# Eighth attention projection issued at unit 7 instead of unit 3

**Trace summary.** The page is one execution under the profiler, slowest core; times in us unless marked ns, Lnnn a source line. Parts: engine busy times, 40 slices in busy tenths (PEclk is TensorE's granted clock), DMA queues, the critical chain, the costliest instruction groups (busy, mean ns, idle before and its releaser), DMA issues.

```text
span 416.0 us, 9668 instructions
## 1 busy us (share of the span) xinstructions
PE 403.0 (97%) x3276; PEld 358.1 (86%) x3277; DVE 253.0 (61%) x501; ACT 230.0 (55%) x505; POOL 79.8 (19%) x101
## 2 busy tenths in 40 slices
PE   6999998999999999999999999999999999999996
PEld 5887886898989898989999898899877889988785
DVE  1677778896646557484746464546877432687750
ACT  4876786353636455464646363344766552476643
POOL 1012115110000101010000002710687200044330
PEclk9999999999999999999999999999999999999999
DMA  8969788688786767677767931724100040220004
GB/s 272 380 190 307 237 318 308 251 307 293 250 302 246 262 233 262 215 275 226 260 211 258 328 131 52 222 80 114 39 2 2 2 152 1 76 76 0 0 0 151
DMA packets 31992, 75.82 MB, mean 182 GB/s; under 512 B 3822, under 2 KB 4078, under 8 KB 31966
## 3 DMA queue, kind: packets, MB, share of 16 engines
q1 hardware_dynamic: 25422, 57.07, 40.5%
q0 software_dynamic: 4080, 14.16, 10.2%
q10 hardware_dynamic: 2464, 4.27, 2.8%
HBM read 56.41 MB, written 15.93 MB: 174 GB/s over the span
## 4 chain that ended last, share of the span: by engine, by line
PE 84%; DVE 6%; ACT 3%; DMA 3%; issue 3%; SPq 1%; ACTq 0%; POOL 0%; DVEq 0%; POOLq 0%
PE bank L1427 7%; PE bank L1432 7%; PE bank L1425 7%; PE bank L1446 7%; PE bank L1448 7%; PE bank L1447 7%; PE bank L1558 5%; PE bank L1541 4%; PE bank L1521 3%; PE bank L1494 3%; PE bank L1493 3%; PE bank L1495 3%; PE bank L1525 3%; PE bank L1399 2%; PE bank L1305 2%
## 5 line engine op out<-in xcount | busy, mean ns | idle before, releaser
L1021 DVE TENSOR_TENSOR w2l<-raw,w2h 128x1024 fp32r<-128x1024 f32 x32 | 37.2, 1221 | 39.6 <-ACT w2h L663 37.9
L1425 PE MATMUL bank<-xh,w1h 128*128 128x240 f32 x256 | 57.7, 273 | 0.8 <-ACT w2h L663 0.8
L1427 PE MATMUL bank<-xl,w1h 128*128 128x240 f32 x256 | 57.6, 275 | 0.0
L663 ACT ACTIVATE w2h<-raw 128x1024 fp32r<-128x1024 f32 x32 | 31.6, 1050 | 46.3 <-PE bank L1448 45.8
L1446 PE MATMUL bank<-w2h,hh 128*128 128x512 f32 x128 | 50.7, 396 | 0.0
L591 POOL TENSOR_SCALAR att<-att,stat,mixw 128x128 f32<-128x128 f32 (+5 forms) x48 | 34.0, 715 | 84.2 <-DVE stat L1205 84.1
L1425 PEld LDWEIGHTS bank<-xh,w1h 128*128 128x128 f32 x256 | 48.8, 190 | 1.4 <-DVE xl L1027 1.2
L1448 PE MATMUL bank<-w2h,hl 128*128 128x512 f32 x128 | 50.0, 391 | 0.0
L1447 PE MATMUL bank<-w2l,hh 128*128 128x512 f32 x128 | 49.9, 390 | 0.0
L1427 PEld LDWEIGHTS bank<-xl,w1h 128*128 128x128 f32 x256 | 48.6, 190 | 0.3
L796 ACT ACTIVATE att<-bank,stat 128x128 f32<-128x128 f32 (+5 forms) x48 | 30.4, 633 | 13.3 <-DVE stat L1196 12.3
(11 more groups left out here) (186 smaller groups left out, 876.8 us busy)
## 6 DMA issues: line engine op xcount, KB each, us to landing
raw<-in_w SPq DMA_DIRECT2D x64, 512.0 KB, 5.6
xr<-tokens_by_expert POOLq DMA_DIRECT2D x8, 512.0 KB, 4.0
tokens_by_expert<-zero POOLq DMA_DIRECT2D x7, 512.0 KB, 5.4
kt_in<-in_kT SPq DMA_DIRECT2D x12, 256.0 KB, 4.5
q_in<-in_qT SPq DMA_DIRECT2D x12, 256.0 KB, 3.6
out<-osb SPq DMA_DIRECT2D x12, 256.0 KB, 2.0
v_in<-in_vR SPq DMA_DIRECT2D x11, 256.0 KB, 3.9
k_in<-in_kR SPq DMA_DIRECT2D x10, 256.0 KB, 4.9
```

The lines of the kernel that those rows point to most:

```text
L663: act.activation(dst, source[:, q, :], ACT.Copy).then_inc(w_hi, 1)
L1021: dve.tensor_tensor(part(low), source[:, q, :], part(high).bitcast(F32), ALU.subtract).then_inc(w_lo, 1)
L1425: pe.matmul(to, w1h[:, dc, at], xh[:, dc, 0:TILE], start=(dc == 0 and fb % 2 == 0), stop=False, skip_group_check=True)
L1427: pe.matmul(to, w1h[:, dc, at], xl[:, dc, 0:TILE], start=False, stop=False, skip_group_check=True)
```

**Old kernel.**

- median of 3 runs: 418.0 us (417.87 to 419.96)
- profiled execution: time, span: 417.59 us, 416.0 us
- TensorE busy: 403.0 us, 97%
- VectorE busy: 253.0 us, 61%
- ScalarE busy: 230.0 us, 55%
- GpSimd busy: 79.8 us, 19%
- share of the chain that ended last: TensorE 84%, VectorE 6%, ScalarE 3%, DMA 3%
- granted TensorE clock: 1.0 of full speed

**Reference program.**

```python
def _moe2_ref(x, w_gate, wq, wk, wv, wo):          # x: 2 x 768 x 512, E = 4, Hd = 64, K = 2
    ...                                            # w: softmax over the two largest gates of a token
    for e in range(E):
        q = x @ wq[e]
        k = x @ wk[e]
        v = x @ wv[e]
        scores = scale * (q @ k.transpose(0, 2, 1))
        scores = np.where(causal, -1000000000.0, scores)
        scores = scores - scores.max(-1, keepdims=True)
        a = np.exp(scores)
        a /= a.sum(-1, keepdims=True) + 1e-09
        ye = a @ v @ wo[e]
        ...                                        # out += w * ye where e was chosen
```

**Modification.**

`PROJECT_AT` holds the unit at which TensorE issues projections 4 to 7 and ScalarE writes their high parts (-1: before unit 0). Its last entry goes from 3 to 7. `LOW_AT`, by which VectorE writes the low parts, stays as it is. On TensorE the 12 products of projection 7 now stand behind the scores of unit 7 and not behind those of unit 3; on ScalarE the two 64x384 activations stand behind the exponential of unit 7 and not behind that of unit 3.

```diff
@@ -310,7 +310,7 @@
         UNITS = E2 * C
         QB_ORDER = (0, 1, 2, 3, 4, 5)
         EARLY = 1
-        PROJECT_AT = (-1, -1, 1, 3)
+        PROJECT_AT = (-1, -1, 1, 7)
         LOW_AT = (-1, -1, 3, 9)
         RECIP_AT, RECIP_FIRST = 2, 2
```

**Predicted.** TensorE was taken as the bound over the whole kernel, but not at the start of a pass. 2.10 - 0.15 = 1.95 us a pass, 3.9 us for two, less perhaps a tenth or two, gave 421.8 us (range 420.0 to 423.2).

**Effect.** The edit cost 0.96% of the run time.

| | before | after |
|---|---|---|
| median of 10 runs each | 418.16 us (417.5 to 419.96) | 422.17 us (421.67 to 423.16) |
| ratio, with 95% interval | | 1.0096 (1.0082 to 1.0109) |
| span of the profiled execution | 416.0 us | 420.6 us |
| TensorE busy | 403.0 us, 97% | 403.9 us, 96% |
| share of the chain on TensorE / VectorE / ScalarE | 84% / 6% / 3% | 81% / 6% / 3% |

A forecast was written before the change was run, and what follows sets the result against it.

The forecast's parts named there:

- What the freed place is worth: Units 4 to 7: without projection 7's products the chain to the weighted values moves forward by only about 0.15 us.
- What it costs at unit 7: At unit 7, where TensorE is nearly always fed, the moved products cost their full 2.10 us in each pass.
- a later gap that closes: After the moves of both passes are summed: perhaps a tenth or two of a us less than 3.9 us.
- ScalarE's activations: Units 3 and 7: ScalarE's two activations, about 1 us, fall beside products and cost nothing at either place.
- The way to the other side: Units between 3 and 7 follow TensorE, win back 2.10 us; time stays 418.0 us (chance of within 0.5%: 0.14).

**Why the prediction was right.**

**The main cause.** A unit is one expert's scores for one block of 128 queries, and a pass runs 24 of them. Early in each pass, between units 3 and 7, a chain through VectorE and ScalarE holds the first weighted values back, and TensorE's other work leaves about 2 us of that time empty; projection 7's 12 products had filled it for almost nothing. At unit 7, where the change puts them, TensorE is the bound and they cost their 2.10 us. Two runs show both halves: with the 12 products issued at unit 3 in addition to unit 7 the kernel took 422.33 us, as much as the changed kernel's 422.17 us; with 11 of the 12 left out at unit 7 it took 418.47 us, as much as the kernel before the change, 418.55 us on that chip.

**What the freed place is worth.** The prediction said that without the products the chain to the first weighted values gains only about 0.15 us, because VectorE's row maximum of unit 4 had waited only 0.16 us for TensorE. From the scores of unit 2 to those of unit 7 the kernel before took 5.39 us and the changed one 5.26 us (second pass 5.37 and 5.26): 0.13 and 0.11 us. In the trace of the changed kernel TensorE waits 0.67 us for GpSimd, 0.67 us for VectorE and 0.31 us for ScalarE there. By these rows that is 1.65 us and not the 1.97 us that the distances give (2.10 - 0.13). Taken from start to start, the same three gaps are 0.82, 0.83 and 0.26 us longer than before the change, 1.91 us: the shown ends are modelled (a product is shown with 0.34 us where the next starts after 0.175 us), and the distance between starts is the safer measure. The chain that ended last agrees: in this stretch it ran through projection 7's products before, and through VectorE's row maxima, reciprocals and low part of projection 6 after.

**What it costs at unit 7.** Forecast was the full 2.10 us, so 1.95 us for a pass. From unit 2 to unit 8 the kernel before took 6.21 us, the changed one 8.19 us: 1.98 us, and 1.99 us in the second pass, 3.97 us together beside 4.01 us by the medians. The forecast of 3.8 us in all had 0.1 us taken off for a later gap that closes; none did, since the lag was still 1.99 us at unit 12 and 2.01 us at unit 23, in the second pass even 2.11 us. The waits behind unit 8 are between instructions that all start from TensorE's scores, so they move with them.

**ScalarE's activations.** They were said to cost nothing at either place. Moved alone, with the products left at unit 3, they gave 418.74 us, 0.2 us over the kernel before by the medians (ratio 1.0017, 1.0001 to 1.0034): they delay the exponential of unit 8 and with it the scores of unit 10, which take its bank, by 0.34 us; at unit 23 the first pass was 0.16 us late and the second 0.37 us. So "nothing" was slightly wrong. Beside the moved products they cost less: by the trace about 0.1 us, from unit 13 of the second pass on. With 11 of the 12 products left out and the activations still at unit 7, the median (418.47 us) did not show them.

**The way to the other side** was that the small units follow TensorE and win the 2.10 us back before unit 7. They did not: the scores of unit 4 came 2.11 us earlier, but those of unit 7 only 0.13 us. With products and activations at unit 5 the kernel took 419.68 us, in between: two of the three waits still lay ahead and were filled, and the first, 0.67 us for GpSimd, stayed.

**Whether VectorE's low part of projection 6 alone sets the chain** was argued, not tested. In the changed kernel it runs from 292.30 to 293.44 us and a reciprocal's first step starts at 293.47 us; but that step also needs the exponential of unit 3, whose sum was read by 293.21 us. So without the low part the chain could have come forward by at most 0.26 us at this step (an estimate from these two times), and ScalarE would hold it next.

The Trainium skill, "TensorE: Matmul & The Clock Gate", in "Step-by-step: what each phase is for", says that only weight loads are pulled ahead and that the matmuls themselves stay in program order. The trace agrees: the products of projection 7 waited for nothing but a low part of VectorE that had ended by 290.11 us (288.97 us and 1.14 us in its row), and yet they started at 296.49 us, behind unit 7's scores, while TensorE was waiting at 291.9 and 294.1 us. That is why the place in the order decides.

**What to carry to other kernels.**

Work on which nothing waits soon is worth most in front of an engine's waits: put it ahead of the first wait of a pipeline that is still filling, and leave it there, even if the engine reads 97% busy over the kernel. To price a move, take two distances between starts: from a fixed point to the first instruction that both orders share behind the old place (is the hole real?), and to the one behind the new place (is the engine the bound there?). Where the next engine's row behind the old place shows only a short wait for this one (0.16 us here), little more than that comes back.

**What had not been expected.**

Up to unit 12 the second pass gave the same loss as the first to 0.01 us. Only behind it do they part: at unit 13 both are 0.1 us later still, and the first pass gives that back by unit 14 while the second keeps it. In the first pass GpSimd also scales the next batch's rows there (six operations of 1.56 us, from 301.77 us); that this makes the difference is not shown. And three waits of TensorE of up to 0.67 us each, 1.65 us in all, in the middle of a dense stretch left the granted clock at 1.0 in that kernel (window from 290.5 to 299.0 us of the kernel after; columns: us, busy time and count by engine, granted clock, DMA share, GB/s):

```profile
290.50:299.00 8.50, 6.85 (x43) 5.70 (x42) 5.86 (x17) 4.73 (x17) 3.27 (x6) 1.00 0.29 81
```

So the move had no second price through the clock. TensorE was busy for 6.85 of these 8.50 us by the modelled ends.
